# Decayed keys of batches 2 and 3 turned by DMA transposes in place of identity columns

**Profile.** One profiled execution on the slowest core, in us unless ns is written; L12 is line 12 of the kernel. 1 busy time (PEld: TensorE's weight loads), 2 busy tenths in 40 slices (PEclk: granted clock), 3 DMA queues, 4 the chain that ended last, 5 costly groups with the idle time before them and its releaser, 6 DMA issues.

```text
span 636.5 us, 15266 instructions
## 1 busy us (share of the span) xinstructions
PE 627.8 (99%) x6182; PEld 604.5 (95%) x6182; DVE 349.4 (55%) x567; ACT 308.1 (48%) x596; POOL 260.1 (41%) x262
## 2 busy tenths in 40 slices
PE   9999999999999999999999999999999999999998
PEld 5778999999999999999999999999999999999997
DVE  7958774346555246555232199759855646453112
ACT  5865545444545444545444476546553545442000
POOL 6857852123332223332211657445654534532110
DMA  9565306207106107103303636143334243221202
GB/s 321 201 244 229 105 2 166 31 12 273 49 3 157 38 13 272 49 3 64 39 13 101 211 85 196 41 125 76 90 85 102 53 121 82 69 63 37 75 1 74
DMA packets 66644, 63.21 MB, mean 99 GB/s; under 512 B 35985, under 2 KB 60049, under 8 KB 66577
## 3 DMA queue, kind: packets, MB, share of 16 engines
q1 hardware_dynamic: 66576, 62.26, 33.3%
HBM read 44.55 MB, written 9.44 MB: 85 GB/s over the span
## 4 chain that ended last, share of the span: by engine, by line
PE 97%; DVE 1%; issue 1%; ACT 0%; DVEq 0%; ACTq 0%
PE banks L825 24%; PE banks L1288 24%; PE banks L855 23%; PE banks L1352 6%; PE banks L1166 6%; PE banks L423 4%; PE banks L487 2%; PE banks L561 2%; PE banks L553 2%; PE banks L1681 1%; PE banks L692 1%; PE banks L750 1%; DVE tail L372 1%; PE banks L712 0%; PE banks L710 0%
## 5 line engine op out<-in xcount | busy, mean ns | idle before, releaser
L839 DVE SCALAR_TENSOR_TENSOR hidL<-banks,hidH 128x384 fp32r<-128x384 f32 x96 | 53.3, 556 | 105.7 <-ACT hidH L835 105.5
L825 PE MATMUL banks<-uH,w1H 128*128 128x384 f32 x288 | 99.8, 347 | 0.0
L855 PE MATMUL banks<-hidH,w2H 128*128 128x384 f32 x288 | 96.7, 336 | 1.2 <-DVE u_t L797 0.5
L825 PE MATMUL banks<-uL,w1H 128*128 128x384 f32 x288 | 96.5, 336 | 0.4 <-DVE uL L807 0.4
L825 PE MATMUL banks<-uH,w1L 128*128 128x384 f32 x288 | 96.7, 336 | 0.0
L855 PE MATMUL banks<-hidH,w2L 128*128 128x384 f32 x288 | 96.5, 335 | 0.0
L855 PE MATMUL banks<-hidL,w2H 128*128 128x384 f32 x288 | 96.3, 334 | 0.0
L835 ACT ACTIVATE hidH<-banks 128x384 fp32r<-128x384 f32 x96 | 46.9, 489 | 71.3 <-PE banks L825 71.3
L409 POOL TENSOR_TENSOR k_end<-qka_sb,tail 112x384 f32<-112x384 f32 x32 | 30.8, 961 | 68.7 <-DVE tail L372 67.2
L855 PEld LDWEIGHTS banks<-hidH,w2H 128*128 128x128 f32 x288 | 54.1, 188 | 2.6 <-issue 1.7
L825 PEld LDWEIGHTS banks<-uH,w1H 128*128 128x128 f32 x288 | 54.1, 188 | 2.0
(11 more groups left out here) (158 smaller groups left out, 1603.9 us busy)
## 6 DMA issues: line engine op xcount, KB each, us to landing
qka_sb<-qka SPq DMA_DIRECT2D x28, 582.5 KB, 6.2
v_sb<-v_nat SPq DMA_DIRECT2D x32, 144.0 KB, 6.1
stage<-w SPq DMA_DIRECT2D x6, 768.0 KB, 5.1
x_dram<-u_t SPq DMA_DIRECT2D x8, 576.0 KB, 3.7
x_f<-x_dram SPq DMA_DIRECT2D x24, 192.0 KB, 2.9
stage<-x_dram SPq DMA_DIRECT2D x8, 576.0 KB, 4.2
out_t<-stage SPq DMA_DIRECT2D x24, 192.0 KB, 2.3
stage<-tok_r_t SPq DMA_DIRECT2D x3, 768.0 KB, 4.3
```

What stands on the lines that cost most here:

```text
L825: last = nc.tensor.matmul(ps[:, 0:HALF], w[:, f, P * k:P * (k + 1)], x[half][:, k, :], start=(k == 0 and i == 0), stop=(k == DM_TILES - 1 ...
L839: nc.vector.scalar_tensor_tensor(hidL[s % 2][:], hid_ps[s % 2][:, 0:HALF], 0.0, hidH[s % 2][:].bitcast(F32), ALU.max, ALU.subtract).then_i ...
L855: last = nc.tensor.matmul(acc[m][:, 0:HALF], w[:, f, P * m:P * (m + 1)], x[s % 2][:], start=(f == 0 and i == 0), stop=(f == F_TILES - 1 an ...
```

**Starting point.**

| what | value |
|---|---|
| median of 3 runs | 637.79 us |
| profiled execution, its own time | 638.23 us |
| profiled execution, span | 636.5 us |
| TensorE products (PE) busy | 627.8 us, 99% |
| VectorE (DVE) busy | 349.4 us, 55% |
| ScalarE (ACT) busy | 308.1 us, 48% |
| GpSimd (POOL) busy | 260.1 us, 41% |
| chain that ended last | PE 97%; score products (L423) 4%, state updates (L487) 2% |

**Task.**

```python
def _attn_ref(q, k, v, alpha):              # B 4, H 8, S 768, D 48, float32
    state = np.zeros((B, H, D, D), dtype=np.float32)
    for t in range(S):
        state = alpha[:, :, t, :, None] * state + np.einsum('bhd,bhe->bhde', k[:, :, t], v[:, :, t])
        y[:, :, t] = np.einsum('bhd,bhde->bhe', q[:, :, t], state)
    return y

x = attn_out.transpose(0, 2, 1, 3).reshape(B, S, H * D)
# first mixer, per batch                     # U 768x32, V 32x768, w_ch1 384x1536, w_ch2 1536x384
u = x + (x.T @ U @ V).T
x2 = u + np.maximum(u @ w_ch1, 0) @ w_ch2
# second mixer                               # w_theta, w_ch 384x384, w_tok 768x768
theta = x2 @ w_theta
u2 = x2 + w_tok_r @ (x2 * cos(theta)) + w_tok_i @ (x2 * sin(theta))
out = u2 + np.maximum(u2 @ w_ch, 0)
```

**Change tried.** In batches 2 and 3 the score products leave out the 48 identity columns. The keys are turned by DMA: ScalarE (`act_k_planes`) and VectorE (`dve_k_planes`) sort the 16-bit halves of `k_end` into two planes, SyncE issues a DMA transpose of them (`turn_k_planes`), and ScalarE (`act_k_turned`) puts the halves together again in `k_nat`. The planes of unit k + 1 are made in the slot in which the turned keys of unit k are put together. The planes lie in the buffer of the last of `y_planes`. GpSimd's keys wait for the planes of two units before. `k_nat` holds chunk before head in all batches. Left out below are the names of the two semaphores and their first value.

```diff
--- before.py
+++ after.py
@@ -97,7 +97,7 @@
         rel = sa("rel", [P, SUBS, SLOT])
         ident_q = [sa(f"ident_q{i}", [P, SUBS, Q_STEP]) for i in range(Q_SLOTS)]
         k_end = [sa(f"k_end{i}", [P, HALF]) for i in range(2)]
-        k_nat = [sa(f"k_nat{i}", [P, 2, CPH, HEAD_DIM]) for i in range(2)]
+        k_nat = [sa(f"k_nat{i}", [P, CPH, 2, HEAD_DIM]) for i in range(2)]
         probs = [sa(f"probs{i}", [P, 2, CPH, SUB]) for i in range(2)]
         updates = [sa(f"updates{i}", [P, HEAD_DIM, PLACES]) for i in range(2)]
         ends = [sa(f"ends{i}", [P, HEAD_DIM, PLACES]) for i in range(2)]
@@ -110,6 +110,7 @@
         v_rep = sa("v_rep", [P, SEQ], F32R)
         g_sb = sa("g_sb", [P, MODEL], F32R)
         turned = sa("turned", [P, SUBS, HEAD_DIM])
+        k_turned = sa("k_turned", [P, HALF])[:].bitcast(U16)
 
         mlp_scope = ExitStack()
         def sm(name, shape, dt=F32):
@@ -192,6 +193,7 @@
         thirds = [stage[i // 4][:, HALF * (i % 4):HALF * (i % 4 + 1)].bitcast(U16) for i in range(4 * LR_HALF)]
         y_planes, turned_y = ([thirds[2 * LR_HALF * (i // LR_HALF) + i % LR_HALF + at] for i in range(2 * LR_HALF)]
                               for at in (0, LR_HALF))
+        k_planes = y_planes[2 * LR_HALF - 1]
         x_res = [stage[2][:, 0:DM_TILES * HALF].rearrange("p (k n) -> p k n", k=DM_TILES),
                  stage[0][:, HALF:HIDDEN].rearrange("p (k n) -> p k n", k=DM_TILES)]
 
@@ -274,6 +276,12 @@
 
 
 
+        def k_by_dma(b):
+            return not (isinstance(b, int) and b < 2)
+
+        def units_by_dma(b, u):
+            return UNITS * (b - 2) + u
+
         SCORES, OUT = CPH * Q_STEP, CPH * HEAD_DIM
 
         def score_banks(b, u):
@@ -406,8 +414,49 @@
             if alpha_alone(b, u):
                 pool.wait_ge(S[f"qka_in{u % IN_SLOTS}"], qka_count(b, u))
             wait(pool, S["scores_ready"], n - 1)
+            if k_by_dma(b):
+                pool.wait_ge(S["k_planes_done"], PLANE_OPS * (units_by_dma(b, u) - 1) + START)
             nc.gpsimd.tensor_tensor(subs_of(k_end[s][0:PAIR_ROWS, :]), k_of(u), tail[s][0:PAIR_ROWS, :, 1:SUB + 1],
                                     ALU.mult).then_inc(S["k_end_done"], 1)
+
+        PLANE_OPS = 3
+
+        def k_words(u, h):
+            return k_end[u % 2][rows(h), :].bitcast(U16)
+
+        def k_planes_free(eng, b, u):
+            eng.wait_ge(S[f"y_planes_in{2 * LR_HALF - 1}"], 16 * (b - 1))
+            eng.wait_ge(S["k_end_done"], UNITS * b + u + 1)
+            eng.wait_ge(S["k_planes_in"], 16 * units_by_dma(b, u) + START)
+
+        def act_k_planes(act, b, u):
+            k_planes_free(act, b, u)
+            nc.scalar.activation(k_planes[rows(0), :].rearrange("p (w x) -> p w x", w=2),
+                                 k_words(u, 0).rearrange("p (x w) -> p w x", w=2), ACT.Copy
+                                 ).then_inc(S["k_planes_done"], 1)
+
+        def dve_k_planes(dve, b, u):
+            k_planes_free(dve, b, u)
+            taken = k_words(u, 1).rearrange("p (c x) -> p c x", c=CPH)
+            place = k_planes[rows(1), :].rearrange("p (w c x) -> p w c x", w=2, c=CPH)
+            for p in range(2):
+                nc.vector.tensor_copy(place[:, :, :, side(1 - p)],
+                                      taken[:, :, 2 * SUB * p:2 * SUB * (p + 1)].rearrange("p c (t w) -> p w c t", w=2)
+                                      ).then_inc(S["k_planes_done"], 1)
+
+        def turn_k_planes(sp, b, u):
+            sp.wait_ge(S["k_planes_done"], PLANE_OPS * (units_by_dma(b, u) + 1) + START)
+            sp.wait_ge(S["k_nat_done"], UNITS * b + u)
+            sp.dma_start_transpose(k_turned.rearrange("p (x d) -> p x d", d=P), k_planes
+                                   ).then_inc(S["k_planes_in"], 16)
+
+        def act_k_turned(act, b, u):
+            act.wait_ge(S["k_planes_in"], 16 * (units_by_dma(b, u) + 1) + START)
+            act.wait_ge(S["ds_ready"], UNITS * b + u - 1)
+            words = k_nat[u % 2][:].rearrange("p c h n -> p (c h n)").bitcast(U16)
+            taken = k_turned.rearrange("p (w g d) -> p w g d", w=2, d=HEAD_ROW)[:, :, :, 0:HEAD_DIM]
+            nc.scalar.activation(words.rearrange("p (g n w) -> p w g n", g=2 * CPH, w=2), taken, ACT.Copy
+                                 ).then_inc(S["k_nat_done"], 1)
 
         def act_ends(act, b, u):
             n, s = UNITS * b + u, u % 2
@@ -420,8 +469,9 @@
         def score(b, u, c, h, p):
             s = u % 2
             start = first_batch(b) or c == 0 and not (u > 1 and (h, p) == (1, 0))
-            return nc.tensor.matmul(bank[score_banks(b, u)[h]][held(h, p), Q_STEP * c:Q_STEP * (c + 1)],
-                                    k_end[s][rows(h), sub(2 * c + p)], q_slot(u)[rows(h), 2 * c + p, :],
+            skip = HEAD_DIM if k_by_dma(b) else 0
+            return nc.tensor.matmul(bank[score_banks(b, u)[h]][held(h, p), Q_STEP * c + skip:Q_STEP * (c + 1)],
+                                    k_end[s][rows(h), sub(2 * c + p)], q_slot(u)[rows(h), 2 * c + p, skip:],
                                     start=start, stop=True, skip_group_check=True)
 
         def pe_scores(pe, b, u):
@@ -449,13 +499,14 @@
                 wait(act, S["ds_ready"], n if u else n - 1)
                 if u > 1:
                     act.wait_ge(S["y_ready"], n - 1)
-            nc.scalar.activation(k_nat[u % 2][:], scored_ps(b, u)[:, :, :, 0:HEAD_DIM], ACT.Copy
+            nc.scalar.activation(k_nat[u % 2][:].rearrange("p c h n -> p h c n"), scored_ps(b, u)[:, :, :, 0:HEAD_DIM], ACT.Copy
                                  ).then_inc(S["k_nat_done"], 1)
 
         def dve_mask(dve, b, u):
             n = UNITS * b + u
             dve.wait_ge(S["scores_ready"], n + 1)
-            dve.wait_ge(S["k_nat_done"], n + 1)
+            if not k_by_dma(b):
+                dve.wait_ge(S["k_nat_done"], n + 1)
             if not first_batch(b) and u:
                 dve.wait_ge(S["updates_done"], updates_before(b, u))
             wait(dve, S["y_ready"], n - 1)
@@ -482,10 +533,10 @@
             for c, h, p in [(c, h, p) for c in range(CPH) for h, p in LAST]:
                 i, at = places[p]
                 cols = slice(at + HEAD_DIM * c, at + HEAD_DIM * (c + 1))
-                at = HEAD_DIM * (CPH * h + c)
+                at = HEAD_DIM * (2 * c + h)
                 wide = HEAD_ROW if h == 0 else HEAD_DIM
                 last = nc.tensor.matmul(bank[i][HEAD_ROW * h:HEAD_ROW * h + wide, cols],
-                                        k_nat[s][held(h, p), :, :, :].rearrange("p h c n -> p (h c n)")[:, at:at + wide],
+                                        k_nat[s][held(h, p), :, :, :].rearrange("p c h n -> p (c h n)")[:, at:at + wide],
                                         v_sb[u][held(h, p), c, HEAD_DIM * h:HEAD_DIM * (h + 1)],
                                         stop=True, skip_group_check=True,
                                         start=first_batch(b) or c == 0 and u == (UNITS - 1 if p else 0))
@@ -773,6 +824,8 @@
             last_pair = (P * (m + 1) - 1) // PAIR_DIM
             act.wait_ge(S["y_done"], UNITS * b + 2 * last_pair + half + 1)
             act.wait_ge(S["partL_done"], PARTS * EARLY)
+            if j == 2 * LR_HALF - 1 and k_by_dma(b):
+                act.wait_ge(S["k_planes_in"], 16 * units_by_dma(b, UNITS) + START)
             words = x_nat[:, CPH * half:CPH * (half + 1), P * m:P * (m + 1)].bitcast(U16)
             nc.scalar.activation(y_planes[j].rearrange("p (w c x) -> p w c x", w=2, c=CPH),
                                  words.rearrange("p c (x w) -> p w c x", w=2), ACT.Copy
@@ -947,15 +1000,22 @@
                 k = group_at(b, s - 1) if nxt is not None else None
                 u = group_at(b, s) if nxt is not None else None
                 if k is not None:
-                    if k < UNITS:
+                    if k < UNITS and not k_by_dma(nxt):
                         act_k_nat(act, nxt, k)
                     if 0 < k <= UNITS:
                         act_updates(act, nxt, k - 1)
                     if k == GROUPS - 1:
                         act_output(act, nxt, k - 2)
                 act_hidden(act, b, s)
+                if nxt is not None and k_by_dma(nxt):
+                    if k is not None and k < UNITS:
+                        act_k_turned(act, nxt, k)
+                    if s == 0:
+                        act_k_planes(act, nxt, 0)
                 if k is not None and 1 < k < GROUPS - 1:
                     act_output(act, nxt, k - 2)
+                if k is not None and k + 1 < UNITS and k_by_dma(nxt):
+                    act_k_planes(act, nxt, k + 1)
                 if u is not None and u < UNITS:
                     act_ends(act, nxt, u)
                 if s in lr1_slots:
@@ -1030,6 +1090,11 @@
                     dve_rel(dve, nxt, u)
                 if s in lr1_slots and not fills:
                     dve_lr(dve, b, 1, lr1_slots.index(s))
+                if k_by_dma(nxt):
```

(14 more changed lines are left out.)

**Predicted.** TensorE, busy 99% of the span, was taken to bound the kernel. From 637.8 us, 3.5 us of columns came off and 0.5 us of ScalarE delay was added: 634.8 us, range 633.2 to 637.2 us.

**Outcome.** Run time went up by 0.87%.

The changed kernel takes 643.98 us (median of 4 runs, 642.51 to 644.73), beside 637.96 us for the kernel before in the same runs: a ratio of 1.0087, 95% interval 1.0074 to 1.0100. It is slower by about 6 us.

A forecast was written before the change was run, and what follows sets the result against it.

The forecast's parts named there:

- The transposes land in 2.8 us against two slots, about 8 us, so they should not be waited for.: Between making the planes and using the keys: the DMA transposes take 2.8 us of about 8 us, so no wait.
- the turned states in front of the group: Group's wait before products starting at 264.11 us: 1.8 us more ScalarE work ends about 264.4, some 0.3 us late.
- 0.5 us for ScalarE's delay in the slots of the third low-rank tile.: Groups there wait for turned states behind added ScalarE work; similar slots of the two batches may cost 0.5 us in all.
- just fit: Slots after the third low-rank tile's: the added ScalarE work still fits, so no delay was priced there.
- 16 x 0.22 = 3.5 us off the path.: Score products of 16 units in batches 2 and 3: dropping 48 of 112 columns saves about 0.22 us each.
- The price per column: From packs of 24 records, 0.81 us at 112 columns and 0.52 at 48: 0.29 us for 64, about 0.22 for 48.

**Why the prediction was wrong.**

It gave 634.8 us and a range of 633.2 to 637.2 us; the kernel took 643.98 us, slower where it said faster.

**The main cause.** The first unit's keys come too late for TensorE. The planes of unit 0 are made in the slot before they are used, not two slots before; in batch 2's attention they were complete at 145.12 us, the DMA transpose landed 4.79 us after its issue, ScalarE's joining copy ended at 150.81 us, and TensorE, which had started its last product ahead of that point at 148.31, stood idle for 2.21 us. Batch 3 lost 0.83 us in the same way. Behind the longer gap the granted clock of the profiled execution was at half for about 3.4 us, 1.6 us more. With unit 0 alone put back on identity columns in both batches, the kernel took 639.19 us in place of 643.98 us; that is 4.8 of the 6 us. That run takes away the wait as a whole; how much of it is the slow transpose, the late planes or the short lead, no run set apart.

**"The transposes land in 2.8 us against two slots, about 8 us, so they should not be waited for."** This is the step that failed, on both sides. The 2.8 us were a median of 36 transposes. Those of the attention output, which have the size of the new ones, already took up to 7.2 us in the kernel before; the slowest was issued at 195.95 us, when the loads of two units and a store of x2 were still in flight. From issue to landing, the 18 of the attention output before and the 16 of the keys after:

```profile
DMA to landing us min/median/max: 2.7/2.8/7.2
DMA to landing us min/median/max: 2.7/3.2/4.8
```

The transpose of unit 0 meets the same kind of traffic: a store of x2 and the loads of one unit were in flight when it was issued, and those of the next unit followed. And the lead of two slots holds only from the second unit on: for unit 0 there was one slot and a bit, 3.4 us from the complete planes to the point at which TensorE asks for the keys. By these rows a transpose of 2.8 us would have landed at about 147.9 and been joined at about 148.8, which is an estimate: some 0.2 us late in place of 2.2.

**The wrong wait was priced.** The prediction looked at the turned states in front of the group. It did not see that the low-rank product (a product of the first mixer's x.T @ U @ V, three tiles of which are made during these slots) also waits for the keys, before the group is reached, and that ScalarE's list is served in order: once the joining copy waits for the DMA, the low-rank copy behind it is late too. With TensorE's wait for the keys before the low-rank product taken out, the kernel still took 642.50 us, because TensorE then waited 1.78 us for the low-rank tile one slot later. With the joining copy also moved to the end of ScalarE's slot it took 640.63 us, and behind each slot with a low-rank tile of batch 2's attention TensorE stood idle for 0.4 to 1.2 us, until 0.2 us after the joining copy had ended. Where only units 4 to 7 went by DMA, so that no added work stood in the low-rank slots, it took 638.35 us, the same as before (ratio 0.9997, interval 0.9987 to 1.0007).

**"0.5 us for ScalarE's delay in the slots of the third low-rank tile."** The slot and the cause, ScalarE's added work, were right; the wait and the size were not. It was not the group that waited for the turned states: the low-rank product waited 0.53 and 0.75 us for the outputs of unit 0, which stand behind the joining copy, and about 0.25 us more was lost each time until the products were at full pace again, near 1.8 us in all. With unit 0 on identity columns these waits were still there (1.4 us). That the later slots "just fit" was right for ScalarE's work.

**"16 x 0.22 = 3.5 us off the path."** With the narrower products alone, and nothing added, the kernel took 636.85 us against 638.29 us: 1.3 to 2.9 us by the interval. The price per column was right for groups that hold scores alone, whose 24 records went from 0.81 to 0.58 us. In a full group scores and carried products are interleaved, and there the whole group went from 1.76 to 1.64 us, 0.12 us in place of 0.22. Two groups of scores alone and six full ones to each batch make 2.4 us in all. About 1.1 us of it was lost again in stalls late in batch 2's attention, which the profile puts down to "issue"; the changed kernel has one of 1.11 us there, and its last two groups with scores lost 1.8 us. Such stalls came in five of the six kernels with narrower products and not in the kernel before. What they are stays open, as no run set them apart, but the traces hold a hint: all seven stalls of 0.39 us or more ended 1.3 to 1.5 us after a 16 KB packet of the DMA queue that the profile calls instruction had landed. TensorE may have been waiting for its own instructions.

**The account.** By the traces of the profiled executions, before and after, the change made TensorE lose about 3.0 us idle and 1.6 us at half clock on unit 0, with some 0.5 us to refill, 1.8 us in the third low-rank slots, and 1.8 us in the stalls of unknown origin; the columns gave back 2.4 us. That makes 6.3 us; less 0.4 us by which the stretch ahead of batch 2's attention happened to be shorter, it is 5.9 us, and the span grew by 5.7 us. The half clock is not needed for the loss: the two executions of the changed kernel with a mean granted clock of 1.000 took 642.51 and 643.99 us. Run by run: the added work alone with all 112 columns cost 6.5 us (644.82 us).

**How the planes came to be late.** One of VectorE's two copies of the first planes took 1.11 us, from 144.01 to 145.12, where the shortest of the 32 took 0.35 us. GpSimd multiplied the next keys from 143.87 to 144.89, and the copy ended 0.2 us after that:

```profile
L443 DVE COPY stage<-k_end x32: 351/358/1171, 143.7 to 301.6; 48x384 uint16<-48x384 uint16 x32
143.87 1.02 POOL L419 TENSOR_TENSOR k_end<-qka_sb,tail 112x384 f32<-112x384 f32 x1 [4.51 <-DVE tail L380]
```

The columns of the first line are the count, the shortest, median and longest in ns, and the first and last start; the second is from GpSimd's timeline. All 32 copies follow one pattern. The 15 that started while a GpSimd instruction was running took 0.60 to 1.17 us, and each ended 0.21 to 0.22 us after that instruction; the 17 others took 0.35 to 0.36 us. The Trainium skill, "SBUF — State Buffer", section "SBUF: two separate sides", says that VectorE and GpSimd share a port pair, which an instruction of GpSimd, or one of VectorE in a two-port mode or with two inputs in SBUF, holds to its end while the other waits. By that page the copy waited for GpSimd, if it ran in such a mode, which no row shows. The trace agrees in its times, 0.8 us over the shortest copy here; no run took GpSimd's work away to prove it.

**What to carry to other kernels.**

When work is moved from the engine that bounds the kernel to a chain of helpers, follow the first unit of the pipeline and not only the steady state: it has less lead, and it meets the loads of the start. List every wait on the semaphore that the new chain raises, the ones in front of neighbouring work too, and read the order of each helper's list: one wait for a DMA in the middle holds up all that stands behind it. Price a transfer by the spread of the like ones and by one that ran among the traffic that it will meet, not by their median, and price columns in the mix of products in which they stand.

**What the runs showed of the hardware.**

A gap of 2.21 us on TensorE was followed by half clock; in the run without the wait for the keys a gap of 1.78 us was too (granted clock 0.50 from 156 to 158 us), while in the run with all 112 columns a gap of 1.76 us was not (1.00 throughout). A wait of two microseconds can thus cost nearly twice its length, and not in every run: two of the four executions of the changed kernel had a mean granted clock of 1.000. DMA transposes of the same size landed in 2.7 to 7.2 us over the kernel before and the changed one; the slowest were issued with loads still in flight, but not all of the spread is explained so: in the changed kernel one of the attention output took 4.3 us with no other load, store or transpose in flight. And a VectorE copy of 16-bit halves took 0.35 us by itself and up to 1.17 us when it started under a GpSimd instruction, ending 0.2 us after it.
